# Moving two of ScalarE's weight casts in the first expert round

## The diff under test

ScalarE casts pieces 0 to 3 ahead of round 0, and pieces 4 and 5 behind the eviction of the first and of the second up block. So that these two casts can stand inside round 0 alone, ScalarE's program for round 0 is written out, and its loop covers rounds 1 to 6. The other engines' programs are the same.

```diff
                         sc.activation(h_hi[:, m % NB, :], h_ps[(DB + m) % NB][:, 0:CAP], ACT.Relu).then_inc(s_hi, 1)
+                        if isinstance(r, int) and r == 0 and m < PC_EXP - 4:
+                            high_piece(0, 4 + m)
                     if what == "down" and m == FB1 - 1:
...
             act.sem_inc(s_yev, TB)
-            for n in range(PC_EXP):
+            for n in range(4):
                 high_piece(0, n)
                 if n == 2:
                     token_columns(0)
-            with act.Fori(0, E - 1) as r:
+            ffn(0, True)
+            with act.Fori(1, E - 1) as r:
                 ffn(r, True)
             ffn(E - 1, False)
```

## The computation

```python
for t in range(S):
    state = alpha[:, :, t, :, None] * state + np.einsum('bhd,bhe->bhde', k[:, :, t], v[:, :, t])
    y[:, :, t] = np.einsum('bhd,bhde->bhe', q[:, :, t], state)
...
logits = x @ w_gate                      # x: 3072 x 384, 8 experts
order = np.argsort(-logits.flatten())    # greedy: best pair first, at most cap tokens per expert
...
for e in range(E):
    mask = assigned == e
    h = np.maximum(x[mask] @ w1[e], 0.0)
    out[mask] = h @ w2[e]                # w1: 384 x 1024, w2: 1024 x 384
...
r = np.maximum(x @ w_in, 0.0)            # w_in: 384 x 2048
return (r * r) @ w_out                   # w_out: 2048 x 384
```

## Where the time went without the edit

| | |
|---|---|
| median of 3 runs | 870.21 us (868.82 to 870.27) |
| profiled execution, its own time | 866.88 us |
| its span | 865.2 us |
| PE busy | 833.9 us (96%) |
| DVE busy | 584.7 us (68%) |
| ACT busy | 320.4 us (37%) |
| DVE's wait for the first `h_hi` of round 0 (L898 on L617) | 3.36 us |
| chain that ended last, whole span | PE 81%, DVE 11%, issue 3%, ACT 2%, DMA 1% |

### One profiled run, no edit

One profiled execution on the slowest core, in us unless ns is written; L12 is line 12 of the kernel. 1 busy time (PEld: TensorE's weight loads), 2 busy tenths in 40 slices (PEclk: granted clock), 3 DMA queues, 4 the chain that ended last, 5 costly groups with the idle time before them and its releaser, 6 DMA issues.

```text
span 865.2 us, 19193 instructions
## 1 busy us (share of the span) xinstructions
PE 833.9 (96%) x7103; PEld 777.8 (90%) x7103; DVE 584.7 (68%) x1414; ACT 320.4 (37%) x654; POOL 122.0 (14%) x139
## 2 busy tenths in 40 slices
PE   7999998898999999999999999999999999999995
PEld 6888885478999999999999999999999999999995
DVE  8899975677687568756875687568656853662331
ACT  3455455541226132513351335133412442262332
POOL 6755430020011001100110011001100110001001
PEclk7999999999999999999999999999999999999998
DMA  6777736050022003300230033003200320230000
GB/s 180 225 225 209 197 125 238 2 174 1 2 101 92 9 0 100 100 0 0 100 100 0 0 100 100 0 5 106 89 0 25 99 76 1 75 101 28 1 1 27
DMA packets 28301, 65.17 MB, mean 75 GB/s; under 512 B 5216, under 2 KB 11360, under 8 KB 28256
## 3 DMA queue, kind: packets, MB, share of 16 engines
q1 hardware_dynamic: 25184, 55.12, 20.3%
q0 software_dynamic: 3072, 9.44, 3.4%
HBM read 55.10 MB, written 9.44 MB: 75 GB/s over the span
## 4 chain that ended last, share of the span: by engine, by line
PE 81%; DVE 11%; issue 3%; ACT 2%; DMA 1%; POOL 0%; SPq 0%; DVEq 0%; ACTq 0%
PE bank L1091 15%; PE bank L1092 14%; PE bank L1093 14%; PE bank L1177 7%; PE bank L1178 6%; PE bank L1179 6%; PE bank L1053 4%; DVE hot L879 3%; PE bank L993 3%; PE bank L1199 2%; PE bank L1011 2%; PE bank L1031 2%; PE bank L976 1%; DVE sq_h L909 1%; PE bank L969 1%
## 5 line engine op out<-in xcount | busy, mean ns | idle before, releaser
L1091 PE MATMUL bank<-x_hi,wi_hi 128*128 128x384 f32 x384 | 132.0, 344 | 0.4 <-DVE x_lo L903 0.4
L1177 PE MATMUL bank<-wo_hi,h_hi 128*128 128x384 f32 x384 | 131.6, 343 | 0.0
L630 ACT CAST h_hi<-sq_h 128x384 fp32r<-128x384 f32 x128 | 65.8, 514 | 174.8 <-DVE sq_h L909 174.0
L1178 PE MATMUL bank<-wo_lo,h_hi 128*128 128x384 f32 x384 | 128.7, 335 | 0.0
L1093 PE MATMUL bank<-x_hi,wi_lo 128*128 128x384 f32 x384 | 128.6, 335 | 0.0
L1092 PE MATMUL bank<-x_lo,wi_hi 128*128 128x384 f32 x384 | 128.6, 335 | 0.0
L1179 PE MATMUL bank<-wo_hi,h_lo 128*128 128x384 f32 x384 | 128.6, 335 | 0.0
L909 DVE SCALAR_TENSOR_TENSOR sq_h<-bank,relu_h 128x384 f32<-128x384 f32 x128 | 71.1, 555 | 64.1 <-ACT relu_h L625 60.7
L922 DVE TENSOR_TENSOR h_lo<-sq_h,h_hi 128x384 fp32r<-128x384 f32 x128 | 71.5, 559 | 40.7 <-ACT h_hi L630 40.3
L617 ACT ACTIVATE h_hi<-bank 128x384 fp32r<-128x384 f32 x64 | 31.3, 492 | 156.2 <-PE bank L1093 156.2
L625 ACT ACTIVATE relu_h<-bank 128x384 f32<-128x384 f32 x128 | 62.5, 488 | 71.6 <-PE bank L1093 70.5
(11 more groups left out here) (179 smaller groups left out, 1606.2 us busy)
## 6 DMA issues: line engine op xcount, KB each, us to landing
raw<-in_w SPq DMA_DIRECT2D x48, 512.0 KB, 3.7
a_sb<-in_alpha SPq DMA_DIRECT2D x48, 96.8 KB, 2.7
k_sb<-in_k SPq DMA_DIRECT2D x48, 96.0 KB, 2.5
q_sb<-in_q SPq DMA_DIRECT2D x48, 96.0 KB, 2.5
v_sb<-in_v SPq DMA_DIRECT2D x24, 192.0 KB, 3.3
x_rows<-x_row SPq DMA_DIRECT2D x24, 192.0 KB, 3.2
staged<-in_w_out SPq DMA_DIRECT2D x6, 512.0 KB, 9.2
raw<-in_w_in SPq DMA_DIRECT2D x3, 512.0 KB, 7.2
```

The costliest lines, as they stand in the source:

```text
L630: sc.copy(h_hi[:, (FB1 + m) % NB, :], sq_h[:, m % 2, :]).then_inc(s_sqhi, 1)
L1091: T.matmul(ps, w_hi, m_hi_, start=start, stop=False)
L1177: T.matmul(ps, h_hi[:, o, toks], wo_hi[:, cols], start=(m == 0), stop=False)
L1178: T.matmul(ps, h_hi[:, o, toks], wo_lo[:, cols], start=False, stop=False)
```

## A guess before measuring

The prediction took TensorE to bound the kernel nearly everywhere, except the first microseconds of round 0, set by ScalarE's late eviction. It summed 870.2 - 2.6 = 867.6 us, range 865.9 to 869.4.

## Timing with the edit

New time over old: 0.9961, so close to no change.

The changed kernel takes 864.31 us (median of 9 runs, 862.68 to 867.46), the kernel before 867.50 us (median of 9 runs, among them the three of the table above, which were its three slowest). The ratio is 0.9961 with a 95% interval of 0.9944 to 0.9978: faster by 0.39%, some 3.4 us (1.9 to 4.9). The profiled execution took 865.56 us, its span is 863.8 us.

A forecast was written before the change was run, and what follows sets the result against it.

The forecast's parts named there:

- What bounds the start of round 0: Round 0's start: ScalarE's late first eviction, handed on by VectorE (idle 3.36 us), sets when TensorE goes on.
- That the two casts, once moved behind the evictions, would hold up nobody: Round 0: VectorE wants the second result only at about 194.5 and piece 4 near 196.6, so neither cast is in its way.
- The count of candidates that VectorE's answer needs: Round 0, before VectorE's answer near 197.8: the count ends by about 196.2, as TensorE also loses short waits.
- That the gain of 2.6 us reaches the end: Behind round 0's reply TensorE is dense and all engines move together, so 2.6 us is expected to reach the end.
- The forecast shift of the eviction, 2.58 us: First up block of round 0: the eviction can start at about 191.27, the 193.85 of before less 2.58.
- The start of the sum, 870.2 us: Whole kernel: the time before the change, 870.2 us, from which the gain of 2.6 us was subtracted.
- The size of the gain, 2.6 us: Round 0: VectorE's full stretch moves as a whole by 2.6 us, the reply coming near 198.0 instead of 200.60.
- The way to the slower side, issue stalls of ScalarE's longer, written-out program: ScalarE's evictions on the chain: about a microsecond at several, four or so giving about 872 us; slower by over 0.2% 0.05.

## Looking back

### Why the prediction was right in its mechanism and wrong in its time

**What bounds the start of round 0: right.** The prediction said that in the first expert round (round 0) ScalarE, by waiting for and casting weight pieces 4 and 5 before it evicted the first block, kept VectorE idle, and VectorE's full stretch behind it kept TensorE waiting. This is the main cause of the measured gain. In one trace of each kernel, with the casts behind the evictions, the first eviction started 2.60 us earlier after round 0's first matmul (2.53 instead of 5.13 us) and TensorE's reply came 2.60 us earlier (9.28 instead of 11.88). Writing out ScalarE's program of round 0 with all casts left ahead gave nothing that could be measured (ratio 0.9990, 0.9973 to 1.0008), and of its two traces the one with TensorE's clock at its full level ended round 0 94.39 us after its first matmul, where the kernel before has 94.24 and the change 91.52. Moving piece 5 alone brought the reply 1.21 us forward, and 2.51 us of extra copies ahead of the eviction pushed it back by 2.50 us. The Trainium skill, in "TensorE: Matmul & The Clock Gate", section "Architectural detail: the array is 16× 32×32, not 1× 128×128", says that ScalarE and VectorE work strictly first in, first out; the trace agrees: in the kernel before the block's last matmul ended at 191.21 us, and its eviction started at 193.85, behind the two casts.

**That the two casts, once moved behind the evictions, would hold up nobody: right.** In the trace of the change the second block's eviction was done 1.05 us before VectorE took it (194.92 and 195.97 us), and VectorE's work on the pieces followed without a wait. The count of candidates that VectorE's answer needs was done 7.4 us after the first matmul, against 7.5 expected, well ahead of the answer at 9.0.

**That the gain of 2.6 us reaches the end: right as a step.** Between the first trace of each kernel it was 2.60 us at the reply of TensorE that waits for VectorE's answer, 2.72 at the end of round 0 and 2.85 at the end of the kernel. The forecast shift of the eviction, 2.58 us, was off by 0.02.

**The start of the sum, 870.2 us: this step failed, and it put the time outside the range.** The prediction subtracted 2.6 from the median of three runs, 870.21 us, and gave 867.6 with 865.9 to 869.4 as the range; 864.31 was measured. Six further runs of the same kernel before took 866.44 to 867.60 us, which made its median 867.50, and 35 more had a median of 867.65 and went from 865.81 to 872.92. From 867.5 the same sum gives 864.9. So of the 3.3 us by which the forecast missed, 2.7 belong to this term and 0.6 to the size of the gain. A warning was there: the profiled execution itself took 866.88 us, below the least of the three (868.82). A range of 3.5 us was narrower than the spread of single runs of an unchanged kernel, 7.1 us.

**The size of the gain, 2.6 us: right for an execution like the profiled one, and on the low side for the mean of all, as far as is known.** Timed, the gain was 3.4 us (ratio 0.9961, 0.9944 to 0.9978) and, in 12 further runs against 35 of before, 3.7 us (ratio 0.9957, 0.9934 to 0.9980); 2.6 us is a ratio of 0.9970 and lies in both intervals, so the difference itself is not proved. But further traces of the old order of casts show two losses that the first one did not have. The old order was traced four times, twice in the kernel before and twice with ScalarE's program written out. In three of them piece 5 landed later, counted from round 0's first matmul (its cast started at 4.40 to 4.79 us instead of 4.17), and the eviction, which stood behind it, started at 5.35 to 5.75 us instead of 5.13. And in two of them TensorE's granted clock fell to its lower level (0.50, 1.2 GHz) behind waits of the engine in this stretch, which lengthened the way from the reply to the end of the round from 82.3 to 83.8 and 84.0 us, a loss of 1.4 to 1.7 us. The changed kernel's two traces have neither: its eviction stands ahead of the late pieces, and its waits came to 0.7 us instead of 2.7. The mean time from round 0's first matmul to its end is 95.29 us over the four traces of the old order and 91.55 us over the two of the new, 3.7 us less, the size of the timed gain. How often each loss strikes is not known from so few traces, and that the change always keeps the clock up is argued from two traces, not shown. The Trainium skill, in "Perfetto Trace Analysis", section "Matmul Optimizations", says that TensorE's power follows its use, so that matmuls should be executed back to back in batches; the two traces of the old order whose clock was low behind the waits fit that, but the two others kept the full clock behind waits of 2.7 and 3.0 us in all, where it fell with 2.3 and 3.5.

**The way to the slower side, issue stalls of ScalarE's longer, written-out program: did not happen.** The program written out alone cost nothing that could be measured (867.83 against 867.65 us, at most 0.7 us by the interval).

### What to carry to other kernels

Where engines go through their lists in order, look for work that waits on a transfer and stands ahead of a result that another engine already waits for; its price is the part of the receiver's idle time that goes away when the result comes at once (here 3.36 us shrank to 0.77, which is the gain of 2.6). It reached the bottleneck engine in full here, where the receiver was busy without a gap from there to the next point at which that engine waits; a receiver with a gap in that stretch was not tried. Forecast a difference from the trace, but take the level it is subtracted from out of all that is known, the profiled execution too, and give the range at least the spread of the runs. Gaps on TensorE cost more than their own length here, in some executions and not in others, so one trace may undersize what closing them gives.

### What was not expected of the hardware

- TensorE's granted clock fell behind short waits, in some executions and not in others. In the trace where piece 5 alone was moved behind the first eviction, with single gaps of at most 1.66 us, it went to 0.50 (1.2 GHz), and the 128x384 matmuls started 0.32 us apart instead of 0.17. In the first of two traces with nothing changed but ScalarE's program of round 0 written out, it was already low behind gaps of 1.1 and 0.5 us. The same program did it in one execution and not in another: the kernel before fell with gaps of 1.3, 0.5 and 1.7 us and kept its clock with 0.6, 0.5 and 1.6; the written-out one kept it with 0.9, 0.5 and 1.6 us.
- A low clock cost nothing where TensorE waited anyway. In that same trace of the written-out program it was low for the last 3.0 us ahead of the reply, and eviction to reply still took 6.75 us; only the 3.5 us behind the reply cost time (1.6 us). With three extra ScalarE copies ahead of the eviction it was low earlier and back before the reply at 200.24 us, and the round ended 2.56 us later for an eviction 2.51 us later. The stretches of that trace (columns: stretch, length, PE busy and instructions, granted clock, DMA share, GB/s):

```profile
190.00:194.00 4.00, 1.63 (x10) 1.00 0.00 0
194.00:198.00 4.00, 3.20 (x32) 0.64 0.00 0
198.00:200.00 2.00, 1.18 (x5) 0.86 0.00 0
200.00:202.00 2.00, 1.76 (x11) 1.00 0.00 0
```

- Round 0's first matmul stood anywhere from 185.86 to 191.85 us in eight traces whose instructions ahead of it are the same. The granted clock ahead of it goes with this in the main: over the first 190 us it was 0.98 and 1.00 in the two earliest (185.86 and 186.89 us), 0.96 in the five between, and 0.95 in the latest. The five still differ by 2.0 us at the same mean clock, so it is not all of it. This spread of 6 us is larger than the whole effect of the change.
